# GpSimd splits the weight chunks that are folded with the softmax, and all folds in the loop run in three float32r products

### What does this kernel compute?

```
# B=2, N=6080, C=256; d_ff=2048; all float32
qn = q / (norm(q, axis=1) + 1e-6);  kn = k / (norm(k, axis=1) + 1e-6)
s = kn.T @ qn / tau                       # per batch: 256 x 256
a = exp(s - max(s)); a /= sum(a, -1) + 1e-9
x = (v @ a).reshape(12160, 256)           # attention over channels
for w_in, w_out in (layer 1, layer 2):    # 256 x 2048, 2048 x 256
    h = maximum(x @ w_in, 0)
    x = (h * h) @ w_out
```

### Which lines change?

GpSimd, which made only constants before, now splits the weight chunks of folds 2 to 15 into a high part (a copy to float32r) and a low part (a subtraction), and batch 0's probabilities too. Folds 2 to 7 become folds by parts like folds 8 to 15; ScalarE and VectorE no longer split chunks for folds. The probabilities of batch 1 are still split by ScalarE and VectorE. In the opening, ScalarE's split of x comes after the exponentials, and a square of an early tile moves into period 0; TensorE has one more step of early logits ahead of fold 1. On VectorE, the transposes of v move from the middle to the end of their periods, and one scaling of logits from the end to the middle.

```diff
@@ -44,6 +44,7 @@
     W_AHEAD = 5
     EARLY = 4
     WARM = 6
+    PLAIN = 2
 
     def wait(engine, semaphore, value):
         if value > 0:
@@ -403,6 +404,34 @@
                                     base=0, pattern=[[-1, P]], channel_multiplier=1).then_inc(consts_set, 1)
             nc.gpsimd.memset(sumsq[:, :, :], 0.0).then_inc(sums_cleared, 1)
 
+            def high(dst, x):
+                return nc.gpsimd.tensor_copy(dst, x)
+
+            def low(dst, x, hi):
+                return nc.gpsimd.tensor_tensor(dst, x, hi.bitcast(f32), ALU.subtract)
+
+            def split_probs():
+                pool.wait_ge(probs_copied, 1)
+                high(p_parts[:, 0, :], probs_t).then_inc(probs_hi, 1)
+                pool.wait_ge(probs_hi, 1)
+                pool.wait_ge(fold_ready, PLAIN)
+                low(p_parts[:, 1, :], probs_t, p_parts[:, 0, :]).then_inc(probs_lo, 1)
+
+            def split_fold(j):
+                b, c = divmod(j, QUADS)
+                pool.wait_ge(w_loaded[c], 32 * (b + 1))
+                if b:
+                    pool.wait_ge(p3_done, (PAIRS - 1) * QUADS + c + 1)
+                elif c >= QUADS // 2:
+                    pool.wait_ge(e_summed, 2 * 3 - 1)
+                high(wsh[:, c, 0:HALF], w_raw[:, c, 0:HALF]).then_inc(fold_hi, 1)
+                pool.wait_ge(fold_hi, j - PLAIN + 1)
+                low(wsl[:, c, 0:HALF], w_raw[:, c, 0:HALF], wsh[:, c, 0:HALF]).then_inc(fold_lo, 1)
+
+            split_probs()
+            for j in range(PLAIN, 2 * QUADS):
+                split_fold(j)
+
         @block.tensor
         def _(pe):
             def product(m, ps, Q, first):
@@ -578,11 +607,11 @@
                 mm.then_inc(fold_ready, 1)
 
             def fold_by_parts(j):
-                c = j - QUADS
-                if c == 0:
-                    pe.wait_ge(probs_lo, 1)
+                b, c = divmod(j, QUADS)
+                if j in (PLAIN, QUADS):
+                    pe.wait_ge(probs_lo, b + 1)
                 pe.wait_ge(fold_taken, j)
-                pe.wait_ge(fold_lo, c + 1)
+                pe.wait_ge(fold_lo, j - PLAIN + 1)
                 for ib in range(CB):
                     ps = ps_t[:, ib * C:(ib + 1) * C]
                     for jb in range(CB):
@@ -595,9 +624,7 @@
 
             def beside(k):
                 j = w_chunk(k)
-                if j is not None and 1 < j < QUADS:
-                    fold(j)
-                if j is not None and QUADS <= j < 2 * QUADS:
+                if j is not None and PLAIN <= j < 2 * QUADS:
                     fold_by_parts(j)
                 if k == SOFT + 1:
                     pe.wait_ge(logits_kept, 1)
@@ -635,9 +662,9 @@
             transpose_probs(0)
             early_logits(5, 6)
             fold(0)
-            early_logits(6, 7)
+            early_logits(6, 8)
             fold(1)
-            early_logits(7, 10)
+            early_logits(8, 10)
             for k in range(PERIODS):
                 dn = k > 0
                 p1(k)
@@ -777,12 +804,6 @@
                 act.wait_ge(probs_ready, 2)
                 copy(p_parts[:, 0, :], ps_t[:, :]).then_inc(probs_hi, 1)
 
-            def split_fold(j):
-                c = j - QUADS
-                act.wait_ge(w_loaded[c], 64)
-                act.wait_ge(p3_done, (PAIRS - 1) * QUADS + c + 1)
-                copy(wsh[:, c, 0:HALF], w_raw[:, c, 0:HALF]).then_inc(fold_hi, 1)
-
             def square_early(e):
                 act.wait_ge(e_used, e + 1)
                 nc.scalar.activation(slots[e][:, :, :], slots[e][:, :, :], ACT.Square).then_inc(e_sq, 1)
@@ -859,9 +880,6 @@
                 u, p = divmod(k, QUADS)
                 if u + 1 < UNITS and p == 4:
                     split_x(u + 1, 0)
-                j = w_chunk(k + 1)
-                if j is not None and QUADS <= j < 2 * QUADS:
-                    split_fold(j)
                 if k < 2:
                     square_early(k + 2)
                 if k == SOFT + 5:
@@ -884,16 +902,15 @@
             nc.scalar.activation(stats[:, 8:9], ones[:, 0:1], ACT.Exp).then_inc(warm, 1)
             take_first(0)
             take_first(1)
-            split_x(0, 0)
             exp(0)
             copy_probs(0)
+            split_x(0, 0)
             split_x(0, 1)
             take_fold(0)
             split_x(0, 2)
             split_w(0)
+            split_x(0, 3)
             square_early(0)
-            split_x(0, 3)
-            square_early(1)
             for k in range(PERIODS + 1):
                 up, dn = k < PERIODS, k > 0
                 u, p = divmod(k, QUADS)
@@ -910,6 +927,8 @@
                 if dn:
                     high(k - 1, G12, F12, c12_sq, d12_done, g12_hi)
                 beside_early(k)
+                if k == 0:
+                    square_early(1)
                 if up:
                     copy_u(k)
                     high(k, G11, F11, c11_sq, d11_done, g11_hi)
@@ -1119,13 +1138,8 @@
                 nc.vector.reciprocal(row_sum, row_sum).then_inc(sums_ready, 1)
 
             def split_probs():
-                dve.wait_ge(probs_hi, 1)
+                dve.wait_ge(probs_hi, 2)
                 low(p_parts[:, 1, :], ps_t[:, :], p_parts[:, 0, :]).then_inc(probs_lo, 1)
-
-            def split_fold(j):
-                c = j - QUADS
-                dve.wait_ge(fold_hi, c + 1)
-                low(wsl[:, c, 0:HALF], w_raw[:, c, 0:HALF], wsh[:, c, 0:HALF]).then_inc(fold_lo, 1)
 
             def beside_early(k):
                 j = w_chunk(k)
@@ -1138,8 +1152,6 @@
                     split_raw(raw_half(k), *raw_parts(k))
                 if LAYER < u < UNITS and p == 1:
                     make_out(u - 1, 0)
-                if u + 1 < LAYER and p in (2, 3):
-                    transpose_x(u + 1, p - 2)
                 if u + 1 < UNITS:
                     if p == 5:
                         split_x(u + 1, 0)
@@ -1147,6 +1159,8 @@
                         split_x(u + 1, 2)
                 if k == SOFT + 3:
                     invert_norms(1)
+                if k == SOFT + 4:
+                    scale_logits(1, [s_acc[:, ib, :] for ib in range(CB)])
                 if k == SOFT + 6:
                     invert_sums(1)
                     split_probs()
@@ -1158,6 +1172,8 @@
 
             def beside_late(k):
                 u, p = divmod(k, QUADS)
+                if u + 1 < LAYER and p in (2, 3):
+                    transpose_x(u + 1, p - 2)
                 j = o_chunk(k)
                 if j is not None:
                     split_o(j)
@@ -1176,16 +1192,11 @@
                         split_x(u + 1, 3)
                 if raw_half(k) is not None:
                     add_raw(raw_half(k))
-                j = w_chunk(k + 1)
-                if j is not None and QUADS <= j < 2 * QUADS:
-                    split_fold(j)
                 if k == SOFT:
                     keep_logits()
                     add_halves(1)
                 if k == SOFT + 1:
                     copy_norm2(1)
-                if k == SOFT + 4:
-                    scale_logits(1, [s_acc[:, ib, :] for ib in range(CB)])
 
             dve.wait_ge(sums_cleared, 1)
             for g in range(TILES):
```

### What did one profiled run look like?

The page is one execution under the profiler, slowest core; times in us unless marked ns, Lnnn a source line. Parts: engine busy times, 40 slices in busy tenths (PEclk is TensorE's granted clock), DMA queues, the critical chain, the costliest instruction groups (busy, mean ns, idle before and its releaser), DMA issues.

```text
span 2067.7 us, 26196 instructions
## 1 busy us (share of the span) xinstructions
PE 2060.5 (100%) x9304; PEld 1724.0 (83%) x9304; DVE 1604.5 (78%) x2452; ACT 1196.7 (58%) x2067; POOL 1.7 (0%) x8
## 2 busy tenths in 40 slices
PE   9999999999999999999999999999999999999999
PEld 8888888888888888888888888888888888888887
DVE  6898887877889777777797877777777777777776
ACT  5766666555566555555566655555555555555554
POOL 0000000000000000000000000000000000000000
PEclk9999999999999999999999999999999999999999
DMA  9402032110211101101112011011011010110111
GB/s 335 111 11 72 31 82 57 43 36 6 58 44 21 41 1 42 31 10 36 46 31 81 6 36 41 1 42 40 0 42 39 2 41 13 29 41 1 40 21 20
DMA packets 224275, 86.90 MB, mean 42 GB/s; under 512 B 193520, under 2 KB 213488, under 8 KB 221584
## 3 DMA queue, kind: packets, MB, share of 16 engines
q1 hardware_dynamic: 219744, 84.21, 15.7%
q10 hardware_dynamic: 4400, 1.02, 0.3%
HBM read 60.29 MB, written 24.90 MB: 41 GB/s over the span
## 4 chain that ended last, share of the span: by engine, by line
PE 96%; DVE 2%; ACT 1%; issue 0%; DMA 0%; SPq 0%; DVEq 0%; ACTq 0%
PE bank L424 16%; PE bank L423 16%; PE bank L425 16%; PE bank L413 14%; PE bank L414 14%; PE bank L415 14%; PE bank L625 2%; DVE gl L947 0%; DVE g_sb L974 0%; PE bank L576 0%; PE bank L540 0%; PE bank L520 0%; PE bank L518 0%; PE bank L516 0%; DMA qk<-in_k 0%
## 5 line engine op out<-in xcount | busy, mean ns | idle before, releaser
L423 PE MATMUL bank<-gh,oh 128*128 128x512 f32 (+1 forms) x1534 | 594.3, 387 | 0.0
L424 PE MATMUL bank<-gl,oh 128*128 128x512 f32 (+1 forms) x1534 | 594.1, 387 | 0.0
L425 PE MATMUL bank<-gh,ol 128*128 128x512 f32 (+1 forms) x1534 | 594.1, 387 | 0.0
L413 PE MATMUL bank<-xh,wsh 128*128 128x512 f32 (+1 forms) x1344 | 523.5, 389 | 0.4 <-ACT p_sb L684 0.3
L414 PE MATMUL bank<-xl,wsh 128*128 128x512 f32 (+1 forms) x1344 | 520.8, 387 | 0.0
L415 PE MATMUL bank<-xh,wsl 128*128 128x512 f32 (+1 forms) x1344 | 520.6, 387 | 0.0
L947 DVE TENSOR_TENSOR gl<-g_sb,gh 128x512 fp32r<-128x512 f32 (+1 forms) x767 | 491.4, 679 | 1.1 <-ACT gh L684 1.0
L684 ACT ACTIVATE gh<-g_sb 128x512 fp32r<-128x512 f32 (+1 forms) x767 | 460.7, 620 | 28.6 <-DVE g_sb L974 28.0
L684 ACT ACTIVATE p_sb<-bank 128x512 f32<-128x512 f32 (+1 forms) x384 | 227.5, 592 | 330.2 <-PE bank L415 329.9
L974 DVE SCALAR_TENSOR_TENSOR g_sb<-g_sb 128x512 f32<-128x512 f32 (+1 forms) x576 | 395.2, 686 | 18.9
L423 PEld LDWEIGHTS bank<-gh,oh 128*128 128x128 f32 x1534 | 287.9, 188 | 58.6 <-DVE gl L947 1.1
(11 more groups left out here) (119 smaller groups left out, 949.8 us busy)
## 6 DMA issues: line engine op xcount, KB each, us to landing
y_mid<-xf SPq DMA_DIRECT2D x10, 1024.0 KB, 3.9
xf<-y_mid SPq DMA_DIRECT2D x10, 1024.0 KB, 5.3
out<-xf SPq DMA_DIRECT2D x160, 64.0 KB, 2.0
v_sb<-in_v SPq DMA_DIRECT2D x72, 128.0 KB, 3.1
qk<-in_q SPq DMA_DIRECT2D x12, 512.0 KB, 5.5
qk<-in_k SPq DMA_DIRECT2D x12, 512.0 KB, 6.4
w_raw<-in_moe_w_in SPq DMA_DIRECT2D x32, 128.0 KB, 3.9
o_raw<-in_moe_w_out SPq DMA_DIRECT2D x16, 256.0 KB, 5.3
```

Of the source, the lines that this page charges most:

```text
L413: nc.tensor.matmul(ps[:, 0:n], wsh[:, c, cols], ah, start=first, stop=False, skip_group_check=not first)
L423: nc.tensor.matmul(ps, oh[:, half, c, cols], hi, start=first, stop=False)
L424: nc.tensor.matmul(ps, oh[:, half, c, cols], lo, start=False, stop=False)
L425: return nc.tensor.matmul(ps, ol[:, half, c, cols], hi, start=False, stop=last)
```

### How long did it take before?

| what | value |
|---|---|
| time, median of 3 | 2069.52 us |
| the profiled execution's own time | 2069.47 us |
| its span | 2067.7 us |
| TensorE (PE) busy | 2060.5 us (100%) |
| VectorE (DVE) busy | 1604.5 us (78%) |
| ScalarE (ACT) busy | 1196.7 us (58%) |
| GpSimd (POOL) busy | 1.7 us, 8 instructions |
| plain folds, L576 | 64 matmul records, 382 ns each |
| folds by parts, L591 to L593 | 96 matmul records, 283 ns each |

### What was expected?

TensorE was taken to bound the kernel. The sum: 2069.5 - 1.7 (six folds) - 0.5 (reordered work) + 1.0 (fold 4's wait) + 0.7 (GpSimd beside busy VectorE) = 2069.0 us, range 2066.8 to 2072.8.

### Faster or slower?

New time over old: 1.0045, so close to no change.

The changed kernel took 2078.83 us (median of five runs, 2077.62 to 2080.32) against 2069.52 us: ratio 1.0045, 95% interval 1.0034 to 1.0056. It is slower by 9.3 us; the profiled execution took 2078.83 us, its span is 2076.8 us, 9.1 us longer than before.

The account below looks back on a forecast made before the run.

Parts of the forecast that it names:

- What bounds the kernel: Whole kernel: TensorE, busy 2060.5 of 2067.7 us; only work taken from it or a wait before it moves the end.
- Six folds give 1.74 us: Batch 0's folds 2 to 7: by parts each holds TensorE 1.44 us instead of 1.73, saving 0.29 us six times.
- The new orders give 0.5 us: TensorE's weight loads waiting on VectorE: longest total 1.1 us, of which reordering the work was allowed to remove 0.5 us.
- Fold 4 waits 0.3 to 1.6 us for its parts: Near 101 us: GpSimd may split chunks 4 to 7 only after the fifth early sum; TensorE waits, say, 1 us.
- Eight operations beside a busy VectorE: 0.7 us allowed: Chunks 4 to 7: GpSimd's eight operations fall where VectorE is the busiest; 0.7 us added.
- strongest way to slower: Chunks 4 to 7: GpSimd's memory use holds VectorE's subtractions, TensorE waits 5.2 us, total 2073.5 us; slower overall given 0.11.
- Batch 1's splits bring nearly nothing: Batch 1: splits move from ScalarE and VectorE to GpSimd; TensorE doesn't wait for them, so nearly no gain.

Follow-up runs that it names:

- the new orders alone: The changed kernel with folds 2 to 7 plain and all splits back on the engines that made them before; 2069.16 us, ratio 0.9999.

### Why was the prediction wrong?

**The outcome and its cause.** I forecast 2069.0 us (2066.8 to 2072.8); it took 2078.83 us, 9.3 us more than before. The main cause is that GpSimd and VectorE hold each other off in SBUF, and VectorE then hands its results to TensorE late. A copy or subtraction of GpSimd keeps VectorE's next instruction with two SBUF inputs from running until it has ended: a square that takes 0.69 us took 1.72 us. With the eight operations of chunks 4 to 7 as GpSimd's only splits, and into a place that no fold reads, the time rose by 4.7 us, from the 2069.16 us of the new orders alone to 2073.89 us. With only batch 1's splits put back on ScalarE and VectorE, the kernel took 2074.47 us, 4.4 us less than with the whole change. VectorE's busy time grew by 13.0 us though eight subtractions of 0.693 us had been taken from it. Measured at the start of ScalarE's ReLU in each period, the changed kernel lost 3.96 and 1.23 us in periods 3 and 4, where GpSimd splits chunks 4 to 7, and 2.57 and 1.25 us in periods 44 and 45; 0.3 us stand at period 2, and less the 0.2 us that period 5 gave back this is the 9.1 us of the span. With the eight operations that no fold reads, periods 3 and 4 lost 3.98 and 1.25 us too; 0.6 us of period 4 are lost with the new orders alone.

**The step that failed.** The forecast had this mechanism as a rival, but in its sum it stood at 0.7 us for the eight operations of chunks 4 to 7, and at nothing for batch 1's splits, because TensorE waits for none of them, and for those of the opening. They cost 4.7, 4.4 and about 1.0 us. Less the 0.6 us that two shorter folds gave back, that is 9.5 of the 9.7 us by which the changed kernel stands above the new orders alone.

The Trainium skill, SBUF — State Buffer, section Who interferes with whom, says that VectorE's second pair of ports is GpSimd's only one, that a VectorE instruction with two SBUF inputs contends with a GpSimd instruction that reads SBUF, and that the second to come waits for the whole of the first. This trace agrees: the 1.72 us of that square, and on the other side a copy of GpSimd that took 1.66 us instead of 0.60 behind a VectorE sum. The page also says that VectorE's instructions with at most one SBUF input, outside its two-port modes, don't contend. The trace agrees there too: additions with one operand in PSUM stayed at 0.68 us and two transposes at 1.29 us beside GpSimd's work. It counts tensor_scalar among those that can enter such a mode; here one on 128x2 elements took 1.26 us instead of 0.22.

**Step by step.**

- *What bounds the kernel*: TensorE, right. It was busy for 2061.8 us against 2060.5, but outside that the span has 15.0 us against 7.2, so most of the loss, 7.8 of 9.1 us, is waiting.
- *Six folds give 1.74 us*: the 0.29 us of one fold was right, the sum of six wasn't. In the two undisturbed periods it came out: 0.23 and 0.24 us shorter than before, and 0.29 us shorter than with the new orders alone. In the other four it didn't reach the end: in three of them TensorE waited for VectorE or GpSimd, and period 6 was no shorter (+0.05 us).
- *The new orders give 0.5 us*: nothing that can be measured. Alone they took 2069.16 us, ratio 0.9999 (0.999 to 1.0009); the opening became about 0.4 us shorter, period 4 lost 0.6 us, and periods 45 and 46 gave 0.55 us back.
- *Fold 4 waits 0.3 to 1.6 us for its parts*: the wait is there, and longer (2.6 us), since the copy began at 100.67 us and was itself held. But it cost little of its own: with plain folds and no wait for GpSimd at all, period 3 lost the same 3.98 us, because VectorE's results were as late. Since the changed kernel's fold there is 0.29 us shorter, up to 0.3 us may be that wait's own. With chunk 4 split 30 us ahead, the time stayed at 2078.78 us; period 3 got 1.4 us shorter and period 1, just behind the new place of the split, 1.1 us longer.
- *Eight operations beside a busy VectorE: 0.7 us allowed*: this is the first term that failed. It measured 4.7 us (as time; 4.6 us in periods 3 and 4, above the new orders alone). The forecast named the mechanism as its strongest way to slower and worked out 5.2 us for it, near the mark, but gave slower a chance of 0.11, and its range ended at 2072.8 us, below the 2073.5 us of that very case. VectorE had hardly an idle moment there (with the new orders alone it is busy for 11.63 of the 12 us from 96 to 108 us), so little of a held instruction could be made up for.
- *Batch 1's splits bring nearly nothing*: wrong in the same way. TensorE waits for none of them, but the first four chunks arrive together and are split while VectorE works through a chain of small steps and squares. With batch 1's splits back on ScalarE and VectorE, periods 44 and 45 lost nothing and the kernel took 2074.47 us, 4.4 us less than with the whole change. The last three chunks, split one by one in later periods, cost at most 0.02 us each against the kernel before; VectorE has slack there (with the new orders alone it is busy for 101.06 of the 120 us from 570 to 690 us).
- *The opening*: the forecast had no term for GpSimd's splits there. Between TensorE's transposes of the probabilities and the ReLU of period 0 the changed kernel took 18.05 us, against 17.03 with the new orders alone and 17.42 before. TensorE waited 0.81 us for a subtraction of VectorE that took 2.19 us instead of 1.09 beside GpSimd's.

The two busy times of VectorE are from these lines of the new orders alone (stretch, its length, then busy us and instructions of PE, PEld, DVE, ACT, POOL; granted clock and DMA last):

```profile
96.00:108.00 12.00, 12.00 (x55) 9.97 (x54) 11.63 (x19) 6.76 (x13) 0.00 (x0) 1.00 0.29 46
570.00:690.00 120.00, 119.83 (x579) 101.38 (x578) 101.06 (x172) 77.92 (x142) 0.00 (x0) 1.00 0.13 28
```

What stays open is small: how the 0.3 us that the changed kernel has lost by period 2 divide up, since the part of the opening ahead of those transposes takes 54.80 to 55.63 us in the six kernels' profiles, and no run shows why.

### What carries over to other kernels?

Work given to GpSimd isn't off the path because nobody waits for it: here its copies and subtractions in SBUF held up VectorE's instructions with two SBUF inputs, and a tensor_scalar on 128x2 elements with one, where they met them, and so such work belongs into the sum at VectorE's expense. Look at VectorE's idle time in the very stretch where GpSimd will run (0.4 of 12 us near fold 4, 19 of 120 us in the later folds). ScalarE's copies kept their length beside GpSimd (0.63 us for two of them at 104 to 108 us, against a mean of 0.62), so the copy of such a pair may be safer there; no run tried that with the subtraction left on GpSimd. When a transfer of work saves TensorE 0.29 us a time, a single instruction held for 1 us can undo three of them.

### What did the runs show of the hardware?

GpSimd's pace by itself was good: a 128x512 copy to float32r took 0.60 us, ScalarE's 0.617, and the subtraction 1.26 us against VectorE's 0.693. So the pair can hold VectorE for 1.9 us, and the turns that the two engines take, one instruction each, lengthen a dense stretch of both: the eight operations of chunks 4 to 7, 7.4 us by these shortest times, took from 100.67 to 111.50 us, 10.8 us.

The changed kernel's times spread over 2.7 us, those of before over 0.3 us. The reason isn't shown. One thing that differs between executions is seen in the windows view (busy us and instructions of PE, PEld, DVE, ACT, POOL, then granted clock): in the changed kernel's profile the clock of TensorE is 1.00 in the stretch of periods 44 and 45,

```profile
556.00:560.00 4.00, 2.52 (x10) 1.91 (x11) 3.80 (x6) 1.20 (x3) 1.26 (x1) 1.00 0.00 0
560.00:564.00 4.00, 3.97 (x18) 2.92 (x16) 3.83 (x10) 1.61 (x3) 0.00 (x0) 1.00 0.01 2
```

and in the profile of the kernel that splits chunk 4 early it is below that in the same stretch, a mixture of its two levels, 1.2 and 2.4 GHz:

```profile
556.00:560.00 4.00, 2.65 (x8) 1.99 (x9) 3.81 (x5) 1.33 (x3) 1.13 (x1) 0.83 0.00 0
560.00:564.00 4.00, 4.00 (x15) 3.38 (x15) 3.83 (x11) 0.90 (x2) 0.00 (x0) 0.74 0.01 2
```

TensorE had idled there for 0.56 and 1.31 us, but in the changed kernel it had too (0.63 and 1.31 us) and kept its clock. In those two periods that kernel lost 4.06 us, the changed one 3.82, so no more than 0.24 us there goes with the slower clock. The changed kernel's profile, 9.1 us longer than before, has a mean granted clock of 1.00 over its whole span, so the clock isn't the cause of the 9 us.
